# Scores within four tokens by element products and turned sums, and the k blocks turned by VectorE and small transfers

**Trace summary.** The page is one execution under the profiler, slowest core; times in us unless marked ns, Lnnn a source line. Parts: engine busy times, 40 slices in busy tenths (PEclk is TensorE's granted clock), DMA queues, the critical chain, the costliest instruction groups (busy, mean ns, idle before and its releaser), DMA issues.

```text
span 704.4 us, 22554 instructions
## 1 busy us (share of the span) xinstructions
PE 681.0 (97%) x10084; PEld 643.7 (91%) x10084; DVE 435.8 (62%) x747; ACT 252.4 (36%) x516; POOL 262.4 (37%) x242
## 2 busy tenths in 40 slices
PE   3888999999999999999999999999999999999998
PEld 2886899999999999999999899999999999999997
DVE  6986666763987654463787764365498651222875
ACT  2245534342445412122246432212245441121553
POOL 6563565561632342251253324142353220030432
PEclk9999999999999999999999999999999999999999
DMA  8432634322001300202102111101000100000000
GB/s 200 109 90 54 156 116 132 104 58 69 2 2 58 81 22 24 69 3 69 26 1 58 47 58 24 47 25 25 25 1 2 36 35 1 1 0 1 1 35 34
DMA packets 22991, 33.46 MB, mean 48 GB/s; under 512 B 3856, under 2 KB 15888, under 8 KB 22896
## 3 DMA queue, kind: packets, MB, share of 16 engines
q1 hardware_dynamic: 21680, 30.07, 15.9%
q10 hardware_dynamic: 1216, 1.97, 1.1%
HBM read 27.31 MB, written 4.72 MB: 45 GB/s over the span
## 4 chain that ended last, share of the span: by engine, by line
PE 93%; issue 3%; POOL 2%; DVE 1%; DMA 1%; ACT 1%; ACTq 0%; POOLq 0%
PE acc L839 8%; PE att L690 7%; PE acc L840 7%; PE acc L844 7%; PE hb L820 7%; PE hb L821 7%; PE hb L822 7%; PE acc L879 5%; PE hb L859 5%; PE hb L861 5%; PE acc L887 5%; PE hb L860 5%; PE acc L880 5%; PE att L737 3%; PE hb L690 1%
## 5 line engine op out<-in xcount | busy, mean ns | idle before, releaser
L1316 DVE SCALAR_TENSOR_TENSOR r_lo<-hb,r_hi 128x386 fp32r<-128x386 f32 (+1 forms) x96 | 53.5, 557 | 177.3 <-ACT r_hi L1034 177.2
L1034 ACT ACTIVATE r_hi<-hb 128x386 fp32r<-128x386 f32 (+1 forms) x96 | 47.2, 492 | 242.6 <-PE hb L822 242.6
L1415 POOL TENSOR_TENSOR k_t<-k_t,blocks 112x512 f32<-112x512 f32 x60 | 82.5, 1377 | 137.9 <-PE att L690 128.7
L1454 POOL TENSOR_TENSOR r_lo<-conv,r_hi 128x384 fp32r<-128x384 f32 x64 | 63.5, 992 | 141.4 <-ACT r_hi L1049 141.4
L839 PE MATMUL acc<-r_hi,w_ch_hi 128*128 128x386 f32 (+1 forms) x288 | 103.1, 358 | 0.0
L820 PE MATMUL hb<-u_hi,w_ch_hi 128*128 128x386 f32 (+1 forms) x288 | 97.7, 339 | 0.0
L821 PE MATMUL hb<-u_hi,w_ch_lo 128*128 128x386 f32 (+1 forms) x288 | 97.5, 338 | 0.0
L840 PE MATMUL acc<-r_hi,w_ch_lo 128*128 128x386 f32 (+1 forms) x288 | 97.3, 338 | 0.0
L822 PE MATMUL hb<-u_lo,w_ch_hi 128*128 128x386 f32 (+1 forms) x288 | 96.9, 337 | 0.0
L1346 DVE SCALAR_TENSOR_TENSOR conv<-hb,convw,conv 128x384 f32<-128x384 f32 x128 | 79.1, 618 | 4.5
L690 PEld LDWEIGHTS att<-q_t,k_t 48*64 48x64 f32 (+5 forms) x3840 | 59.2, 133 | 19.1 <-issue 16.5
(11 more groups left out here) (166 smaller groups left out, 1248.0 us busy)
## 6 DMA issues: line engine op xcount, KB each, us to landing
v_p<-in_vn_dram SPq DMA_DIRECT2D x12, 384.0 KB, 3.9
out_dram<-ostage SPq DMA_DIRECT2D x23, 192.0 KB, 2.3
gates<-in_fT_dram SPq DMA_DIRECT2D x20, 192.0 KB, 3.6
q_t<-in_qT_dram SPq DMA_DIRECT2D x20, 192.0 KB, 3.6
k_t<-in_kT_dram SPq DMA_DIRECT2D x20, 192.0 KB, 3.4
ostage<-in_w_ch_dram SPq DMA_DIRECT2D x14, 192.0 KB, 3.6
conv<-in_w_ch_dram SPq DMA_DIRECT2D x10, 192.0 KB, 3.3
ostage<-in_w_out_dram SPq DMA_DIRECT2D x5, 192.0 KB, 2.6
```

**Timings so far.**

| | before |
|---|---|
| time, median of 3 runs | 707.08 us (705.82 to 708.89) |
| span of the profiled execution, and its own time | 704.4 us, within 0.4% of the median of the runs |
| TensorE matmul busy | 681.0 us (97%), granted clock 0.999 |
| VectorE busy | 435.8 us (62%) |
| ScalarE busy | 252.4 us (36%) |
| GpSimd busy | 262.4 us (37%) |
| chain that ended last, by engine | PE 93%, issue 3%, POOL 2% |
| transfers | 33.46 MB in 22,991 packets |
| full-width take of level 0 (L1134, 128x1024) | 1.31 us each |
| half-width take of a level (L1140, 128x512) | 0.85 us each |

**Computes.**

```python
for t in range(S):
    state = f[:, :, t, :, None] * state + np.einsum('bhd,bhe->bhde', k[:, :, t], v[:, :, t])
    y[:, :, t] = np.einsum('bhd,bhde->bhe', q[:, :, t], state)
...
u = x + (x.transpose(0, 2, 1) @ U @ V).transpose(0, 2, 1)
x = u + np.maximum(u @ w_ch1, 0.0) @ w_ch2
h = np.maximum(x @ w_in, 0.0)
out = (h * sigmoid(conv3(h, conv_w))) @ w_out
```

**Modification.** For the nine later duos, the products of tokens within the same four (the self sums, level 0 and level 1) leave TensorE. VectorE and GpSimd multiply q and k element by element, VectorE sums the products over the head width with reductions that turn 32x32 blocks, 16 transfers (`move_near`) bring the sums to the token's own partition, and one masked copy takes them at step 4. The transposes of k leave TensorE too: VectorE turns 32x32 blocks of k into `near_p`, and 16 transfers (`move_k_end`), each with 256 runs of 128 or 64 bytes, put them where the update reads them, now in `k_t` itself. Levels and T move one slot up, U keeps its slot, so that U is two slots behind T. k of the next duo is loaded after U in place of T. `rank_sum` now lies in a buffer of `conv` and waits for it, and the state tile has six places in place of eight in the later batches.

```diff
-STATES = 8
+STATES, EARLY_STATES = 6, 8
+NEAR = 4
+NEAR_STEPS = 3
+TAKE_AT = 4
...
                     s = (len(STEPS) + 1) * j + i + (st == Y and j < DUOS - 1) - (st == EVEN or (j, st) == (0, 0))
 
+                    s -= 0 <= st <= T and (j, st) != (0, 0)
...
+def on_pe(n, st):
+
+    return n < DUOS or st >= 2
...
-        k_end = sb("k_end", [P, EW])
+        near_p = sb("near_p", [P, WIDE])
+        near_sums = sb("near_sums", [P, NEAR * NEAR, GROUPS])
+        near_parts = sb("near_parts", [P, 4, NEAR, GROUPS])
...
+        rank_sum = conv[0:RANK, 0, :]
...
-                    sp.wait_ge(turned, turns(set_before(n)))
+                    sp.wait_ge(update_done, updates(set_before(n)))
...
+            def move_near(n):
+
+                sp.wait_ge(near_summed, near_step(n, NEAR_STEPS - 1))
+                if n > DUOS:
+                    sp.wait_ge(near_added, near_duos(n - 1))
+                for i in range(NEAR):
+                    for part in range(4):
+                        sp.dma_start(near_parts[i::NEAR, part, :, :].rearrange("p j g -> p (j g)"),
+                                     near_sums[C // 2 * part:C // 2 * (part + 1), NEAR * i:NEAR * (i + 1), :].rearrange(
+                                         "p j g -> p (j g)")).then_inc(near_moved, 16)
+
+            def move_k_end(n):
+
+                sp.wait_ge(k_turned_ready, n - DUOS + 1)
+                for part in range(4):
+                    width = C // 2 if part % 2 == 0 else D - C // 2
+                    for quarter in range(4):
+                        sp.dma_start(
+                            k_end_of(n)[C // 2 * quarter:C // 2 * (quarter + 1), :].rearrange(
+                                "p (g par d) -> p g par d", par=2, d=D)[:, :, part // 2, C // 2 * (part % 2):C // 2 * (part % 2) + width],
+                            near_p[C // 2 * part:C // 2 * (part + 1), :].rearrange(
+                                "p (g quarter d) -> p g quarter d", quarter=4, d=C // 2)[:, :, quarter, 0:width]).then_inc(k_end_moved, 16)
...
-                    if set_before(n) is not None:
-                        pe.wait_ge(x_copied, copies(set_before(n)))
                     own_sums(range(2))
                 if st < LEVELS:
                     c = 1 << st
+                    if near(n) and st == 2:
+                        pe.wait_ge(x_copied, copies(set_before(n)))
...
-                    pe.wait_ge(k_end_ready, turns(n))
+                    if n < DUOS:
+                        pe.wait_ge(k_end_ready, turns(n))
+                    else:
+                        pe.wait_ge(k_end_moved, k_end_moves(n))
+                        pe.wait_ge(last_taken, 2 * last_levels(n))
...
+            def sum_near(n, i):
+
+                if i == 0 and n > DUOS:
+                    dve.wait_ge(near_moved, near_moves(n - 1))
+                    dve.wait_ge(near_taken, near_duos(n - 1))
+                if i == 0:
+                    combos, width = near_sums[:, 0::NEAR + 1, :], WIDE
+                elif i == 1:
+                    combos, width = near_sums[:, 1:12:10, :], WIDE // 2
+                else:
+                    combos, width = near_sums[:].rearrange("p (i j) g -> p i j g", i=NEAR)[:, 0:2, 2:4, :], WIDE
+                made = near_p[:, 0:width].rearrange("p (c g n) -> p c g n", g=GROUPS, n=32)
+                if i == 2:
+                    for first in range(2):
+                        add = nc.vector.tensor_reduce(combos[:, first], made[:, 2 * first:2 * first + 2], AXIS.X, ALU.add,
+                                                      apply_transpose=True)
+                    add.then_inc(near_summed, 1)
+                else:
+                    nc.vector.tensor_reduce(combos, made, AXIS.X, ALU.add, apply_transpose=True).then_inc(near_summed, 1)
+
+            def near_masks():
+
+                dve.wait_ge(level_taken, taken(DUOS - 1, 0))
+                odd = first_mask[:].rearrange("p (n four) -> p n four", four=4)[:, :, 2:4]
+                nc.vector.tensor_tensor(odd, odd, masks[:, 1, :].rearrange("p (n two) -> p n two", two=2),
+                                        ALU.add).then_inc(masks_ready, 1)
+
+            def take_near(n):
+
+                if n == DUOS:
+                    dve.wait_ge(masks_ready, 5)
+                dve.wait_ge(near_moved, near_moves(n))
+                parts = near_parts[:].rearrange("p (par two) j g -> p par two g j", two=2)
+                sums = near_sums[:].rearrange("p c g -> p (c g)")[:, 0:BLOCKS * NEAR]
+                nc.vector.tensor_tensor(sums.rearrange("p (par g j) -> p par g j", par=2, j=NEAR),
+                                        parts[:, :, 0], parts[:, :, 1], ALU.add).then_inc(near_added, 1)
+                dve.wait_ge(near_added, near_duos(n))
+                dve.wait_ge(y_done, outputs(set_before(n)))
+                nc.vector.copy_predicated(
+                    scores[set_of(n)][:].rearrange("p (g m j) -> p g m j", g=BLOCKS, j=NEAR),
+                    first_mask[:].rearrange("p (o m j) -> p o m j", o=1, j=NEAR).broadcast_to([P, BLOCKS, C // NEAR, NEAR]),
+                    sums.rearrange("p (g o j) -> p g o j", o=1, j=NEAR).broadcast_to(
+                        [P, BLOCKS, C // NEAR, NEAR])).then_inc(near_taken, 1)
+
+            def near_attention(n, st):
+
+                i = set_of(n)
+                q, k = q_t[q_of(n)][0:PR, :], k_t[i][0:PR, :]
+                if st == EVEN:
+                    dve.wait_ge(loaded_q[q_of(n)], 32 * q_use(n))
+                    dve.wait_ge(loaded_k[i], 32 * set_use(n))
+                    if n == DUOS:
+                        dve.wait_ge(near_cleared, 1)
+                        dve.wait_ge(k_padded, 16 * 17)
+                    else:
+                        dve.wait_ge(k_end_moved, k_end_moves(n - 1))
+                    nc.vector.tensor_tensor(near_p[:].rearrange("p (four n) -> p four n", four=4),
+                                            fours(q_t[q_of(n)][:]), fours(k_t[i][:]),
+                                            ALU.mult).then_inc(selves_ready, 1)
+                    dve.wait_ge(gates_ready, n + 1)
+                    dve.wait_ge(selves_ready, selves(n))
+                    even = split_blocks(q, 1)[:, :, 0, 0]
+                    nc.vector.tensor_tensor(even, even, split_blocks(gates[i][0:PR, :], 1)[:, :, 0, 0],
+                                            ALU.mult).then_inc(q_ready, 1)
+                    sum_near(n, 0)
+                    return
+                dve.wait_ge(near_made, 2 * (n - DUOS) + st + 1)
+                dve.wait_ge(pairs_ready, paired(n, 0))
+                if st == 0:
+                    odd = split_blocks(q, 1)[:, :, 1, 0]
+                    nc.vector.tensor_tensor(odd, odd, products(gates[i], blocks[i], 1), ALU.mult).then_inc(q_ready, 1)
+                else:
+                    if n == DUOS:
+                        near_masks()
+                    dve.wait_ge(q_ready, scaled(n, 0))
+                    view = split_blocks(q, 2)[:, :, 1, :]
+                    nc.vector.tensor_tensor(view, view, block_product(products(gates[i], blocks[i], 1), 2, 0),
+                                            ALU.mult).then_inc(q_ready, 1)
+                sum_near(n, st + 1)
...
+                elif st == T and n >= DUOS:
+                    if n == DUOS:
+                        dve.wait_ge(k_padded, 16 * 17)
+                    else:
+                        dve.wait_ge(k_end_moved, k_end_moves(n - 1))
+                    dve.wait_ge(level_done, levels(n, LEVELS - 1))
+                    dve.wait_ge(k_ready, gated(n, LEVELS - 1))
+                    dve.wait_ge(near_summed, near_step(n, NEAR_STEPS - 1))
+                    nc.vector.transpose(near_p[:], k_t[i][:]).then_inc(k_turned_ready, 1)
...
+                dve.wait_ge(g_lo_ready, 2 * N2 * b - 1)
+                nc.vector.tensor_copy(rank_sum, sums[0]).then_inc(rank_summed, 1)
...
+            def make_near(n, i):
+
+                q, k = fours(q_t[q_of(n)][:]), fours(k_t[set_of(n)][:])
+                pool.wait_ge(k_ready, gated(n, 0))
+                pool.wait_ge(near_summed, near_step(n, i))
+                if i == 0:
+                    nc.gpsimd.tensor_tensor(near_p[:, 0:WIDE // 2].rearrange("p (c n) -> p c n", c=2), q[:, 1::2], k[:, 0::2],
+                                            ALU.mult).then_inc(near_made, 1)
+                    return
+                pool.wait_ge(q_ready, scaled(n, 0))
+                made = near_p[:].rearrange("p (i j n) -> p i j n", i=2, j=2)
+                nc.gpsimd.tensor_tensor(made, q[:, 2:4].rearrange("p j (o n) -> p o j n", o=1).broadcast_to([P, 2, 2, WIDE // 4]),
+                                        k[:, 0:2].rearrange("p i (o n) -> p i o n", o=1).broadcast_to([P, 2, 2, WIDE // 4]),
+                                        ALU.mult).then_inc(near_made, 1)
```

(81 more changed lines are left out.)

44 lines of the change are left out of this document (24 added, 20 removed).

**Predicted.** The prediction took the TensorE chain, 97% busy, to set the end. From 707 us it took 29 off and added 28 and 5, about 711 us, then put the likeliest case at 706 us, range 684 to 728.

**After the run.** Change in run time: +20.4%.

The changed kernel takes 852.34 us (849.31 to 853.59), against 706.62 us for the kernel before measured beside it: 1.2044 times as long, 95% interval 1.2013 to 1.2074. It is slower by 146 us, far outside the forecast range of 684 to 728 us.

What follows compares the result with a forecast made beforehand.

Steps and rivals of the forecast that it cites:

- likeliest case: Whole kernel: about 711 us from the sum, put a little lower at 706 us since alike issues may go faster.
- no change: Whole kernel: the forecast's call for 706 us against 707 us before; chance of same 0.17.
- slower: Whole kernel: the outcome that the changed kernel takes longer than the one before; chance 0.41.
- Removed from TensorE: Nine later duos: own sums with level 0, level 1 and transposes leave TensorE, 3.24 us a duo, 29 us in all.
- The wait ahead of the update: First two duos of each batch: TensorE waits about 4.7 us for 16 transfers of turned k, six duos, 28 us.
- In the third duo of a batch the transfers should hide: Third duo of each batch: its slots are doubled, so the moves of turned k should hide and add no wait.
- VectorE is 62% busy, so most of it hides: Later duos: VectorE's added work, perhaps 4 us a duo, GpSimd as much, mostly hides because VectorE is 62% busy.
- all boundaries and shared loads: Batch boundaries and weight loads sharing the queue with the moves: adds perhaps 5 us.

**Why the prediction was wrong.**

**What the time is made of.** The main cause of the 146 us is that the change put serial chains of small steps on other engines ahead of TensorE, which had been 97% busy, and that TensorE's clock fell behind the waits. With k turned by TensorE as before the change, the kernel took 773.3 us in place of 852.3; with the scores within four tokens on TensorE as before, 775.4. In the trace of the changed kernel TensorE is idle 127 us longer than before: 62.8 us for the transfers that bring turned k to the update, 37.2 us for the k gate behind a wide GpSimd product ahead of level 2, 10.7 us for score copies that come late behind VectorE's added work and the transfers of the sums, and 16.8 us at the start. Its busy time is 20 us longer although 29 us of matmuls were taken away, so about 50 us went to the lower clock. (Busy time times the missing share of the granted clock, summed over stretches of 1 us, gives 56 us; before the change it gives nothing.) 127 - 29 + 50 is 148 us; the spans differ by 147 us. The forecast called its likeliest case, 706 us, no change, yet gave that 0.17 and slower 0.41; as none of its terms led above 728 us, that slower came out was allowed for and not foreseen.

**Removed from TensorE, forecast 29 us: right, as far as the runs show.** With nearly all transfers and most of the wide product left out, TensorE was busy 658.2 us, 23 us less than before, at a clock of 0.987; the same sum over its granted clock puts about 8 us down to the stretches at the lower level. The gain was there and was overrun.

**The wait ahead of the update: right in kind, mis-sized.** The update reads turned k, which one queue brings in 16 transfers. The forecast was 0.43 us an issue, so that the last leaves 6.6 us after the first (15 steps of 0.43 us are 6.5), then a landing, and a wait of 4.7 us in six of nine duos, 28 us. The chain was as described: in the first duo of a batch the first issue stood 2.5 us behind the place of the old transposes (forecast 2.6) and the last landing took 1.9 us (forecast about 2). But an issue took 0.65 us from one to the next, 10.5 us in all, and the wait was 7.7 us; the six such waits sum to some 47 us. I had taken the 0.43 us from a load out of device memory, another kind of transfer, and the forecast was even lowered from 711 to 706 us since issues might go faster when they are alike, for which no row spoke. The 0.43 us was also only the length of one issue; from the start of the load before it to its own start it was 0.48 us. Issuing the same 16 transfers with an eighth of their runs changed the kernel only from 852 to 847 us: their number is what costs. The Trainium skill, page "DMA: Bandwidth & Descriptors", section "Why small descriptors are slow (HBM only)", exempts transfers within SBUF from the penalty of small descriptors. The runs agree: with an eighth of the runs a transfer landed after 1.7 us in place of 1.9.

**"In the third duo of a batch the transfers should hide": wrong.** There the update stands four slots behind the place of the transposes in place of two, but in these slots VectorE is in the convolution and ran behind. TensorE passed the place of the transposes at 261.15 us and reached the update at 274.05; VectorE's transpose began only at 265.66:

```profile
261.15 0.34 PE L978 MATMUL acc<-w_out_hi,r_hi 128*128 128x384 f32 x1
...
265.66 1.24 DVE L1447 STREAM_TRANSPOSE near_p<-k_t 128x1024 f32<-128x1024 f32 x1
...
266.92 10.78 SPq L630 DMA_DIRECT2D k_t<-near_p  x16
...
279.00 1.53 PE L809 MATMUL att<-v_p,k_t 64*48 64x48 f32 x64 [4.95 <-DMA k_t<-near_p]
```

The chain from there to the update took 13.34 us, and the slots give 12.9 us, so nearly all of the wait of 4.95 us is VectorE's late start of 4.5 us. The three third duos waited 15.6 us in all. So all nine updates waited, 62.8 us against the forecast 28 us. I had counted slots from TensorE's side; the engine that starts the chain stood elsewhere in the same list.

**"VectorE is 62% busy, so most of it hides": the step that failed in its argument, and the largest miss.** The scores within four tokens were booked as a gain, 23 us of matmuls less, and the work put in their place was charged nothing. But an average says nothing on a chain. VectorE and GpSimd have room, yet level 2 waits for a GpSimd product of 2.1 us, a VectorE sum of 0.7 us, a GpSimd product of 4.06 us and a gate product of 1.8 us, one after the other, and these waits are 37.2 us. With the self sums and levels 0 and 1 back on TensorE and nothing else changed the kernel took 775.4 us: these scores cost 77 us net, where the forecast had a gain of 23 us. With k turned on TensorE again in their place it took 773.3 us: the turning costs 79 us, where the forecast was 22 us (28 less the 6 us of transposes). The two sum to 156 us, a little over the 146 us, so the rest of the change has no cost that shows. Both are single executions, and 10 us of the two overlap.

**The start and the sums: forecast 5 us for all boundaries and shared loads, measured 27 us.** 16 transfers that zero the padding of q held SyncE's queue just ahead of the loads of the fourth duo:

```profile
60.72 11.34 SPq L579 DMA_DIRECT2D q_t<-near_sums  x16
```

Bringing the sums by one transfer and the padding by two, in a kernel that already had one move of k and an eighth of the wide product, took it from 741.5 to 714.3 us. TensorE's wait at the start fell from 12.0 to 1.4 us, its waits for score copies from 16.8 to 8.6 us.

**The clock: not in the forecast at all.** After a wait of 7.72 us the feed-forward matmuls started every 0.32 us, 1.2 GHz, for 5.7 us (granted clock 0.50), and then every 0.17 us, 2.4 GHz. The Trainium skill, page "TensorE: Matmul & The Clock Gate", section "What's actually happening", names 1.2 GHz as the rate of an idle TensorE; the trace agrees. With matmuls that nobody reads put into these waits the kernel did 468 matmuls more and took 835.6 us in place of 852.3, at a clock of 0.957 in place of 0.903, and the same update took 0.94 us in place of 1.53. Some 27 of the 50 us came back by this, as TensorE's other work took 674.4 us in place of 701.5; but the added matmuls are 84.4 us of work, and the waits they filled fell by 74.6 us only. Before the change the granted clock was 0.999, so no row of its feed-forward had shown what a wait costs. Its first 16 us held a hint: there, among waits of 7.16 and 2.18 us, 64 products of level 1 took 1.93 us, and 1.11 us later on. But the granted clock reads 1.00 there too, so that this was the clock is not shown.

**What stays open.** The split of the 50 us between single waits was not measured. The kernel with nearly no transfers and an eighth of the wide product still took 714.3 us, 1.0121 times the kernel before, with 17.5 us of waits on k gates and score copies; whether other slots for these steps would let the 29 us come through was not tried. Nor was a kernel with both parts back on TensorE and only the slots and buffers as changed, so their own cost is bounded by sums alone. Nor was a second queue for the moves, or a single transfer for all 16.

**What to carry to other kernels.**

Taking 3 us of work from an engine that is 97% busy is worth 3 us only if nothing is put ahead of its next step: cost what replaces it as a chain, from its first input to the step that waits, and not by the busy share of the engines that do it. Count transfers, not bytes, when many small ones leave one queue in front of a wait, and price one from a transfer of the same kind. And where a kernel holds TensorE's clock at 1.0, count more than the wait: here the matmuls behind a wait of 7.72 us ran at half speed for 5.7 us, and those behind one of 4.08 us for 6.7 us.

**What the runs showed of the hardware.**

- Transfers within SBUF of 32 partitions followed each other on SyncE's queue every 0.65 us with 256 runs of 64 to 128 bytes, and every 0.63 us with 32 such runs; loads of 192 KB from device memory in the same kernel followed every 0.4 to 0.5 us.
- A VectorE pass that turns 32x32 blocks of 128x1024 float32 took 1.23 us, and one that turns and sums them 1.24 us, no more than a masked copy of that size (1.33 us). GpSimd's element product of 128x1024 with repeated operands took 4.06 us, VectorE's product of the same size, without repeated operands, 2.02 us:

```profile
L1342 DVE TENSOR_TENSOR near_p<-q_t,k_t 128x1024 f32<-128x1024 f32 x9 | 18.2, 2018 | 14.3 <-DMA q_t<-in_qT_dram 14.3
...
L1304 DVE TRANSPOSE_TENSOR_REDUCE near_sums<-near_p 128x32 f32<-128x1024 f32 x9 | 11.1, 1236 | 0.0
L1447 DVE STREAM_TRANSPOSE near_p<-k_t 128x1024 f32<-128x1024 f32 x9 | 11.1, 1234 | 0.0
```
